# Moving the state's product and the decay transposes ahead of the row transposes on TensorE

**Profile.** The page is one execution under the profiler, slowest core; times in us unless marked ns, Lnnn a source line. Parts: engine busy times, 40 slices in busy tenths (PEclk is TensorE's granted clock), DMA queues, the critical chain, the costliest instruction groups (busy, mean ns, idle before and its releaser), DMA issues.

```text
span 772.3 us, 13488 instructions
## 1 busy us (share of the span) xinstructions
PE 686.0 (89%) x5113; PEld 643.0 (83%) x5113; DVE 430.9 (56%) x829; ACT 238.8 (31%) x457; POOL 137.9 (18%) x208
## 2 busy tenths in 40 slices
PE   5677889998998969998899888999799997998698
PEld 4567879987898959997799877998699986998597
DVE  6896953377642874449643585338754395116411
ACT  2454421252213522144211632225321442124111
POOL 2552310023000230013100131002300122003200
PEclk9888999999999999999999999999999999999799
DMA  7881102202202112022021110120220200000000
GB/s 190 219 238 22 31 1 42 42 31 42 42 1 63 21 31 42 1 72 42 1 42 32 53 31 7 36 57 16 42 42 1 73 1 1 1 31 0 1 1 31
DMA packets 108129, 32.29 MB, mean 42 GB/s; under 512 B 100879, under 2 KB 106538, under 8 KB 108074
## 3 DMA queue, kind: packets, MB, share of 16 engines
q1 hardware_dynamic: 99840, 18.88, 12.3%
q10 hardware_dynamic: 8234, 12.60, 4.9%
HBM read 26.75 MB, written 4.72 MB: 41 GB/s over the span
## 4 chain that ended last, share of the span: by engine, by line
issue 56%; PE 21%; DVE 9%; POOL 9%; ACT 2%; DMA 1%; POOLq 0%; ACTq 0%; SPq 0%; DVEq 0%
POOL g_lo L380 6%; PE bank L630 3%; PE bank L632 3%; PE bank L631 3%; PE bank L620 3%; PE bank L622 3%; PE bank L621 3%; DVE scratch L565 1%; DMA q_in<-in_q_dram 1%; DVE k_hat L542 1%; POOL rstd L385 1%; DVE scratch L571 1%; PE bank L673 1%; DVE state L509 1%; DVE decay L529 1%
## 5 line engine op out<-in xcount | busy, mean ns | idle before, releaser
L600 DVE SCALAR_TENSOR_TENSOR g_lo<-bank,g_hi 128x384 fp32r<-128x384 f32 x96 | 53.0, 552 | 179.1 <-ACT g_hi L460 179.1
L460 ACT ACTIVATE g_hi<-bank 128x384 fp32r<-128x384 f32 x96 | 47.1, 491 | 256.2 <-PE bank L622 256.2
L565 DVE SCALAR_TENSOR_TENSOR scratch<-scratch,small_t 128x384 f32<-128x384 f32 x128 | 79.2, 622 | 82.3 <-ACT scratch L449 78.6
L380 POOL TENSOR_TENSOR g_lo<-scratch,g_hi 128x384 fp32r<-128x384 f32 x64 | 66.4, 1038 | 226.0 <-DVE g_hi L577 226.0
L620 PE MATMUL bank<-xn_hi,w_ch_hi 128*128 128x384 f32 x288 | 102.2, 355 | 4.5 <-DVE xn_lo L605 4.5
L630 PE MATMUL bank<-w_ch_hi,g_hi 128*128 128x384 f32 x288 | 99.2, 345 | 0.9 <-DVE g_lo L600 0.9
L622 PE MATMUL bank<-xn_hi,w_ch_lo 128*128 128x384 f32 x288 | 99.8, 346 | 0.0
L621 PE MATMUL bank<-xn_lo,w_ch_hi 128*128 128x384 f32 x288 | 99.5, 345 | 0.0
L632 PE MATMUL bank<-w_ch_lo,g_hi 128*128 128x384 f32 x288 | 97.3, 338 | 0.0
L631 PE MATMUL bank<-w_ch_hi,g_lo 128*128 128x384 f32 x288 | 97.2, 337 | 0.0
L630 PE MATMUL bank<-w_out_hi,g_hi 128*128 128x384 f32 x192 | 68.3, 356 | 25.3 <-POOL g_lo L380 25.0
(11 more groups left out here) (78 smaller groups left out, 1211.9 us busy)
## 6 DMA issues: line engine op xcount, KB each, us to landing
a_in<-in_alpha_dram SPq DMA_DIRECT2D x24, 192.0 KB, 3.4
k_in<-in_k_dram SPq DMA_DIRECT2D x24, 192.0 KB, 2.6
q_in<-in_q_dram SPq DMA_DIRECT2D x24, 192.0 KB, 3.3
v_in<-in_v_dram SPq DMA_DIRECT2D x24, 192.0 KB, 3.2
scratch<-in_moe_w_ch_dram ACTq DMA_DIRECT2D x12, 384.0 KB, 3.9
out_dram<-scratch ACTq DMA_DIRECT2D x24, 192.0 KB, 1.9
scratch<-in_moe_w_in_dram ACTq DMA_DIRECT2D x24, 64.0 KB, 3.2
scratch<-in_moe_w_out_dram ACTq DMA_DIRECT2D x4, 384.0 KB, 4.9
```

The costliest lines, as they stand in the source:

```text
L380: nc.gpsimd.tensor_tensor(g_lo[:, n % LAG, :], cv[:, n % LAG, :], g_hi[:, n % LAG, :].bitcast(F32), ALU.subtract).then_inc(glo_done, 1)
L460: nc.scalar.activation(g_hi[:, n % LAG, :], ps_h[n % 2][:, 0:W], ACT.Relu).then_inc(zhi_done, 1)
L565: nc.vector.scalar_tensor_tensor(out=cv[:, n % LAG, :], in0=h[:, n % 2, w + tap:w + tap + W], scalar=taps[:, tap, n:n + 1], in1=cv[:, n % ...
L600: nc.vector.scalar_tensor_tensor(out=g_lo[:, n % LAG, :], in0=ps_h[n % 2][:, 0:W], scalar=0.0, in1=g_hi[:, n % LAG, :].bitcast(F32), op0=A ...
```

**Old kernel.**

- time, median of 3: 770.61 us (769.77 to 776.35)
- profiled execution: its time, its span: 774.16 us, 772.3 us
- granted TensorE clock, mean: 0.971 of full speed
- PE busy: 686.0 us (89%)
- DVE busy: 430.9 us (56%)
- ACT busy: 238.8 us (31%)
- POOL busy: 137.9 us (18%)
- PE idle before the row transposes (L742), all windows: 13.1 us, of which 12.1 waits for DVE at L592
- PE idle before the products of w_ch1 (L620): 4.5 us, waits for DVE at L605

**Computes.**

```python
for t in range(S):                       # per batch and head
    state = alpha[t][:, None] * state + outer(k[t], v[t])
    y[t] = q[t] @ state
x = y as [B, S, 384]
h = relu(x @ w_in)                       # 384 -> 1024
x = (h * sigmoid(conv3(h))) @ w_out      # 1024 -> 384
xn = (x - mean) / sqrt(var + 1e-6) * g_ln
out = x + relu(xn @ w_ch1) @ w_ch2       # 384 -> 1536 -> 384
```

**Modification.** In the plan, "a" and "upd" now stand for TensorE's part alone; VectorE's parts get names of their own, "dec" (the scan of the decay) and "add" (the update of the state). In `lead_in` and in most places of `window` the new items stand right behind the old ones, so no engine's order changes. At one place the order on TensorE changes: the product of chunk A and the transposes of alpha for chunk Bc are listed after the third "row" instead of after the third "norm". VectorE's "add" and "dec" stay behind the third "norm".

```diff
-                  ("row", 2): [("out", A)],
-                  ("norm", 2): [("x", A), ("upd", A), ("a", Bc)],
+                  ("row", 2): [("out", A), ("upd", A), ("a", Bc)],
+                  ("norm", 2): [("x", A), ("add", A), ("dec", Bc)],
...
-                  ("proj2", 3): [("upd", Bc)],
-                  ("z", 5): [("a", Cc)],
+                  ("proj2", 3): [("upd", Bc), ("add", Bc)],
+                  ("z", 5): [("a", Cc), ("dec", Cc)],
...
# VectorE's run()
-                    elif what == "a":
+                    elif what == "dec":
                         dve.wait_ge(a_turned, chunks(it, n + 1))
...
-                    elif what == "upd":
+                    elif what == "add":
                         if has_update(n):
                             new_state(it, w, n)
```

More of the change, by code:

```diff
@@ L82, in lead_in @@
     def lead_in(n):
-        plan = [("a", 0)] + [("inv", (0, i)) for i in range(NI)] + [("qk", 0), ("small", 0), ("a", 1)]
+        plan = [("a", 0), ("dec", 0)] + [("inv", (0, i)) for i in range(NI)] + [("qk", 0), ("small", 0), ("a", 1), ("dec", 1)]
         left = [("piece", i) for i in range(NPIECE)]
@@ L95, in lead_in @@
                 some_pieces(2)
-                plan += [("out", u), ("upd", u)]
+                plan += [("out", u), ("upd", u), ("add", u)]
             if u + 2 < n:
-                plan.append(("a", u + 2))
+                plan += [("a", u + 2), ("dec", u + 2)]
             some_pieces(1)
@@ L122, in window @@
         mlp += [("res", j) for j in range(TPW)]
-        beside = {("gate", 0): [("out", prev), ("upd", prev)],
-                  ("gate", 1): [("a", A)],
+        beside = {("gate", 0): [("out", prev), ("upd", prev), ("add", prev)],
+                  ("gate", 1): [("a", A), ("dec", A)],
                   ("hid", 3): [("x", prev)],
```

**Effect.** The edit cost 1.0% of the run time.

The changed kernel takes 778.99 us (median of 16 runs, 774.03 to 785.21), beside 770.03 us for the kernel before (768.73 to 776.41): a ratio of 1.0105, 95% interval 1.0077 to 1.0133. That is some 8 us more by the ratio (9.0 us between the two medians), twice the 4.0 us that were forecast and outside the range. The profiled execution of after took 780.51 us, its span is 778.7 us, and its mean granted clock 0.963 (before: 0.971).

What follows compares the result with a forecast made beforehand. Between the two MLPs the row chain, not TensorE's work, was taken as the bound; 3 x 1.2 + 3 x 0.3 = 4.5 us, taken as 4.0 us for matmul overlap, gave 774.6 us, from 771.5 to 778.

Steps and rivals of the forecast that it cites:

- the range: Whole kernel: 771.5 to 778 us around 774.6 us, with a chance of 0.89 for within 1%.
- the chain of the normalised rows: Between the two MLPs: normalised rows (VectorE), transposes (TensorE), high part (ScalarE), low part (VectorE), then first product of w_ch1.
- The chain bounds the stretch, not TensorE's work: Between the MLPs the row chain binds; TensorE idles 0.15 us ahead of the first transposes, far more behind.
- The delay is the moved length less 0.15 us of idle time: At the first row transposes: 0.86 + 0.47 - 0.15 us later in second windows, 0.47 - 0.15 us in first ones.
- the overlap of matmuls: May save some tenths of a us of each delay, so 4.0 us was taken instead of 4.5 us.
- its way to no loss: TensorE in truth free well before the first row transposes, so the moved 1.33 us fits in: near 770 us.
- The work leaves a place where it was nearly free: Behind the row transposes, in TensorE's wait for the third tile, product (0.86 us) and decay transposes (0.47 us) delayed nothing.
- a remote way to lose more than 1%: The clock falls in the longer idle stretch ahead of w_ch1; chance 0.08 for slower by over 1%.

**Why the prediction was wrong.**

The kernel became 1.05% slower (interval 0.77% to 1.33%), some 8 us, for two reasons of about the same size. The moved work delays the chain of the normalised rows, as was forecast. And the stretch that it left empty ahead of the second MLP lets TensorE's clock fall to 1.2 GHz at the start of that MLP, in four of the loop's six windows of the profiled execution instead of one, at about 1.55 us each: the three falls more make 4.7 us, the delay 4.0 us. This second cost was counted as nothing, and it is the main cause of the miss.

1. *The chain bounds the stretch, not TensorE's work: right.* In every window of the changed kernel the first product of w_ch1 waits for the low part of the third tile.

2. *The delay is the moved length less 0.15 us of idle time, about 1.2 us in second and 0.3 us in first windows, 4.0 us in all: right.* (The sum was 4.5 us, of which 0.5 was taken off for the overlap of matmuls.) With the empty stretch filled by idle transposes, so that the clock stayed full, the second window's first product of w_ch1 came 90.14 us after the first window's, against 89.02 us before: 1.12 us. In first windows the time from the copy of the scores (ScalarE) to that product went from 7.58 to 7.80 us: 0.22 us, by these rows of before and after.

```profile
99.60 1.08 ACT L430 ACTIVATE sc<-bank 128x512 f32<-128x512 f32 x2 [6.30 <-PE bank L673]
...
107.18 0.44 PE L620 MATMUL bank<-xn_hi,w_ch_hi 128*128 128x384 f32 x1 [0.74 <-DVE xn_lo L605]
```

```profile
99.08 1.09 ACT L430 ACTIVATE sc<-bank 128x512 f32<-128x512 f32 x2 [6.32 <-PE bank L673]
...
106.88 0.45 PE L620 MATMUL bank<-xn_hi,w_ch_hi 128*128 128x384 f32 x1 [1.17 <-DVE xn_lo L605]
```

Three of each make 3 x 1.12 + 3 x 0.22 = 4.0 us. So TensorE was not free well ahead of the first row transposes, which the prediction had as its way to no loss.

3. *The work leaves a place where it was nearly free, and nothing is lost there: wrong; this is the step that failed.* The place had a use. While TensorE waited for the third tile, the product and the decay transposes kept it running up to the product of w_ch1 (in first windows the decay transposes alone, for a part of that wait). The prediction saw that the stretch would now be empty and named a falling clock, but only as a remote way to lose more than 1%, and put no term for it in the sum. The profiled execution has three falls more in the loop than before: 3 x 1.55 = 4.7 us. With the delay that makes 8.7 us. From that copy of the scores to the first product of w_ch1 in the last batch, where the change no longer acts, the kernel before takes 650.88 - 99.60 = 551.3 us and after 659.54 - 99.08 = 560.5 us, 9.2 us longer.

The trace of the kernel before held the case itself. In the first window of the last batch there is neither a product nor a next chunk's decay transposes to put into the stretch: the first product of w_ch1 waits 1.17 us there, as in every window of the changed kernel, and soon after it matmuls take 0.52 us, with a granted clock of 0.66 from 650.88 to 655.88 us. (After, the same window kept a clock of 1.00.)

```profile
650.88 0.44 PE L620 MATMUL bank<-xn_hi,w_ch_hi 128*128 128x384 f32 x1 [1.17 <-DVE xn_lo L605]
...
652.25 0.52 PE L620 MATMUL bank<-xn_hi,w_ch_hi 128*128 128x384 f32 x1
```

4. *That the emptied stretch is the cause, and not the delay or the work put ahead, is shown from both sides.* With the change left as it is and the stretch filled with eight transposes that nobody reads, none of the six windows fell, and the ratio was 1.0032 (0.9991 to 1.0073), about 2.5 us over the kernel before; its interval stands wholly below the change's 1.0077 to 1.0133. With the stretch emptied in first windows alone and nothing delayed (the decay transposes moved into an earlier wait of TensorE), two of three first windows fell and the ratio was 1.0074 (1.0037 to 1.0111). With only the decay transposes moved, it was 1.0075, with two of three first windows falling again; with only the product moved, 1.0041 (0.9997 to 1.0086), with falls in two of three second windows.

5. *The range.* It ended at 778.0 us, with the delay as its only sure part. Whether a given window falls differs between windows with the same rows. Over the six profiles, of the loop's stretches with 1.17 us of idle time ahead of w_ch1 eight of twelve fell, of those with 0.73 to 0.74 us three of nine, of those with 0.31 us or less one of fifteen (and that one had begun earlier). So falls can spread the time by some multiples of 1.55 us, which no single profile shows.

The Trainium skill, page "TensorE: Matmul & The Clock Gate", part 1 ("What's actually happening"), says that the lower clock is the default and that activity lifts it, and that the number of slow matmuls at the start of one kernel varies from run to run. The trace agrees with the first: 1.2 GHz comes behind an emptier stretch, and 2.4 GHz is back while TensorE goes on without a wait. Of the second it shows a like thing in the middle of one execution: in the kernel before, the same order gives a full 1.00 in the second batch's first window and 0.66 in the third's.

Falls were counted in one profiled execution of each kernel. The mean granted clock of all timed runs says that the changed kernel lost more clock in the others too: its median is 0.966 over 16 runs, against 0.972 over 31 runs of the kernel before and 0.978 over 10 with the stretch filled. An estimate from these and the spans: (1 - 0.966) x 777 - (1 - 0.972) x 769 = 4.9 us of full clock lost to the change, beside the 4.7 us of three falls.

What stays open is the exact split for the median, and the size in the weaker cases: with the stretch emptied and nothing delayed the ratio makes 5.7 us (2.9 to 8.6), where two falls more in the loop of its profile make 3.1 us. The last batch, which the change leaves alone, has falls too that differ between executions. Why one window falls and another with the same rows doesn't, no run here shows.

**What to carry to other kernels.**

In this kernel idle time on TensorE ahead of a long run of products wasn't free space, and work that filled it wasn't free to move away. Before such a move, ask what the clock does behind the emptier stretch, and look at the granted clock in the few microseconds after it, window by window, since a mean of 0.97 hides it. If such work is moved, count both the delay at its new place and the fall at its old one; here they were 4.0 and about 4.7 us. When a profile already shows one such fall in the untouched kernel, as this one did at 470 and at 652 us, more of them are to be reckoned with, and a term for it belongs in the sum.

**What the runs showed of the hardware.**

- A fall behind a stretch in which TensorE's single waits were 1.39 and 1.17 us made matmuls of 128 x 384 take 0.52 us instead of 0.34, from 107.88 to 110.76 us of the profile; such a fall cost about 1.55 us in the end (90.52 us from window to window against 88.97). VectorE and ScalarE kept their speed: the low part of the second MLP's hidden rows took 0.56 us on VectorE and the copy ahead of it 0.49 us on ScalarE, in stretches with a fall and without.
- Eight transposes of a constant, 1.09 us of work that nobody reads, took the falls behind the first product of w_ch1, in the loop's six windows, from four to none and the ratio from 1.0105 to 1.0032.
- The rows of a stretch alone don't settle whether it falls: of three first windows with the same order and 0.73 to 0.74 us of idle time the kernel before had a fall in one.
